# One reduction for the maxima of q and k in an attention kernel followed by two MoE layers

## What was changed

The two banks that take a chunk's projections of q and k become one PSUM tensor of two banks, and the arrays of their negated maxima lie side by side. One reduction over both replaces the two. Whoever waited for k's maxima, and the subtraction that waited for q's, now wait for this one instruction.

```diff
-            q_neg, k_neg, k_pos = ([small[:, (2 * n + i) * TILES:(2 * n + i + 1) * TILES] for i in range(2)]
-                                   for n in range(3))
-
-            ps_q = [pb(f"ps_q{i}") for i in range(2)]
-            ps_k = [pb(f"ps_k{i}") for i in range(2)]
+            neg = [small[:, 2 * i * TILES:2 * (i + 1) * TILES].rearrange("p (w t) -> p w t", w=2) for i in range(2)]
+            q_neg, k_neg = ([b[:, w, :] for b in neg] for w in range(2))
+            k_pos = [small[:, (4 + i) * TILES:(5 + i) * TILES] for i in range(2)]
+
+            ps_qk = [a.enter_context(nc.psum_tensor(f"ps_qk{i}", [P, 2, 512], F32)) for i in range(2)]
+            ps_q, ps_k = ([b[:, w, :] for b in ps_qk] for w in range(2))
...
-            q_max_done = sem("q_max_done")
...
-                            k_in, q_in = (b[r][:, 0:CT * FEAT].rearrange("p (g f) -> p g f", f=FEAT) for b in (ps_k, ps_q))
+                            both = ps_qk[r][:, :, 0:CT * FEAT].rearrange("p w (g f) -> p w g f", f=FEAT)
+                            q_in = both[:, 0, :, :]
                             top = q_neg[par][:, tiles_of(c)]
                             dve.wait_ge(proj_done, NC * i + c + 1)
-                            nc.vector.tensor_reduce(k_neg[par][:, tiles_of(c)], k_in, AX.X, ALU.max, negate=True,
+                            nc.vector.tensor_reduce(neg[par][:, :, tiles_of(c)], both, AX.X, ALU.max, negate=True,
                                                     apply_absolute_value=True).then_inc(k_max_done, 1)
-                            nc.vector.tensor_reduce(top, q_in, AX.X, ALU.max, negate=True,
-                                                    apply_absolute_value=True).then_inc(q_max_done, 1)
-                            dve.wait_ge(q_max_done, NC * i + c + 1)
+                            dve.wait_ge(k_max_done, NC * i + c + 1)
```

## The computation

```python
def phi(x):
    proj = einsum('bhsd,df->bhsf', x, w_phi)
    proj = proj - max(abs(proj), axis=-1, keepdims=True)
    return concatenate([exp(proj), exp(-proj)], axis=-1)
q_p, k_p = phi(q), phi(k)
kv = einsum('bhsf,bhsd->bhfd', k_p, v)
z = sum(k_p, axis=2)
num = einsum('bhsf,bhfd->bhsd', q_p, kv)
den = einsum('bhsf,bhf->bhs', q_p, z)[..., None] + 1e-06
x = num / den
...
```

## Baseline

| what | value |
|---|---|
| time, median of 3 runs | 1872.11 us (1869.73 to 1874.26) |
| profiled execution: its time | 1869.81 us |
| profiled execution: its span | 1868.2 us |
| busy PE, DVE, ACT, POOL | 95%, 61%, 41%, 21% of the span |
| stretch 80 to 250 us (attention): busy PE, DVE, ACT, POOL | 161.90, 141.58, 115.86, 39.44 of 170.00 us |
| granted TensorE clock in that stretch | 1.00 of full speed |

### Profiler output for the unedited kernel

How to read it: one execution, slowest core, us unless ns; L and a number is a source line. 1 busy time by engine, 2 the same in 40 slices (tenths; PEclk the granted TensorE clock), 3 DMA queues, 4 the chain that set the end, 5 groups by cost and what they waited for, 6 DMA issues and landing times. The chain is left out here.

```text
span 1868.2 us, 30416 instructions
## 1 busy us (share of the span) xinstructions
PE 1768.0 (95%) x9360; PEld 1421.7 (76%) x9361; DVE 1138.9 (61%) x1792; ACT 757.9 (41%) x1689; POOL 393.2 (21%) x516
## 2 busy tenths in 40 slices
PE   8999999996999999999999999999589999999997
PEld 7888888884777777777777777777468888888885
DVE  6888888885777777777777777676632222222222
ACT  6666766663444444444444444443111111111111
POOL 2222222221222222222222222200111221222121
PEclk9999999998999999999999999999889999999999
DMA  4434344432444343535353444410565115111510
GB/s 151 155 117 154 123 147 133 137 109 74 165 156 160 135 163 123 191 118 180 130 184 118 175 138 155 143 46 1 203 228 209 45 39 214 45 45 39 215 46 28
DMA packets 75924, 239.96 MB, mean 128 GB/s; under 512 B 9390, under 2 KB 9518, under 8 KB 70768
## 3 DMA queue, kind: packets, MB, share of 16 engines
q1 hardware_dynamic: 66928, 209.87, 32.2%
q0 software_dynamic: 8960, 29.63, 4.5%
HBM read 144.04 MB, written 96.21 MB: 129 GB/s over the span
## 5 line engine op out<-in xcount | busy, mean ns | idle before, releaser
L718 PE MATMUL ps_h<-x_hi,w_in_split 128*128 128x512 f32 x1152 | 389.5, 399 | 15.8 <-POOL x_lo L646 11.3
L732 PE MATMUL ps_y<-w_out_split,g_hi 128*128 128x512 f32 x1152 | 357.3, 391 | 11.7 <-DVE g_lo L934 11.7
L718 PEld LDWEIGHTS ps_h<-x_hi,w_in_split 128*128 128x128 f32 x1152 | 217.2, 189 | 93.8 <-issue 27.8
L677 POOL TENSOR_TENSOR e_split<-e_raw,e_split 128x512 fp32r<-128x512 f32 x128 | 165.5, 1293 | 578.2 <-ACT e_split L823 578.2
L732 PEld LDWEIGHTS ps_y<-w_out_split,g_hi 128*128 128x128 f32 x1152 | 214.6, 188 | 63.9 <-DVE g_lo L934 19.8
L817 ACT ACTIVATE angle<-angle,half_pi 128x512 f32<-128x512 f32 x144 | 104.3, 724 | 375.2 <-DVE angle L957 375.2
L718 PE MATMUL ps_h<-x_lo,w_in_split 128*128 128x512 f32 x576 | 225.6, 392 | 0.0
L732 PE MATMUL ps_y<-w_out_split,g_lo 128*128 128x512 f32 x576 | 224.5, 390 | 0.0
L1239 PE MATMUL ps_out<-w_sb,t_hi 128*128 x624 | 199.4, 400 | 1.8 <-DVE t_lo L1406 1.8
L1226 PE MATMUL ps_hid<-w_sb,r_hi 128*128 x624 | 175.6, 403 | 2.6 <-DVE r_lo L1386 1.7
L934 DVE TENSOR_TENSOR g_lo<-g,g_hi 128x512 fp32r<-128x512 f32 x144 | 130.6, 907 | 74.5 <-ACT g_hi L799 70.1
(11 more groups left out here) (167 smaller groups left out, 2928.3 us busy)
## 6 DMA issues: line engine op xcount, KB each, us to landing
expert_weights_split<-e_split SPq DMA_DIRECT2D x128, 512.0 KB, 3.8
w_sb<-expert_weights_split SPq DMA_DIRECT2D x40, 1024.0 KB, 5.9
e_raw<-in_moe_w SPq DMA_DIRECT2D x128, 256.0 KB, 3.0
vv<-in_v_pad SPq DMA_DIRECT2D x32, 640.0 KB, 3.9
place<-in_qk_t SPq DMA_DIRECT2D x16, 576.0 KB, 6.5
qk<-in_qk_t SPq DMA_DIRECT2D x16, 576.0 KB, 6.6
x_transposed<-room POOLq DMA_DIRECT2D x32, 288.0 KB, 6.1
place<-x_transposed SPq DMA_DIRECT2D x9, 1024.0 KB, 7.5
```

Of the source, the lines that this page charges most:

```text
L677: nc.gpsimd.tensor_tensor(e_split[f % 2][:, 1, :], e_raw[f % 2][:, :], e_split[f % 2][:, 0, :].bitcast(F32), ALU.subtract).then_inc(elo_do ...
L718: ins = nc.tensor.matmul(ps_h[bank(f)][:, :], w, x[:, c, :], start=(c == 0 and w is hi and x is x_hi), stop=(c == KD - 1 and w is lo))
L732: ins = nc.tensor.matmul(ps_y[j][:, :], x, wout_s[:, f, s, :], start=(f == 0 and n == 0), stop=(f == FT - 1 and n == 2))
```

## On the chip

Slower: a run takes 0.6% more time than it did.

The changed kernel takes 1883.76 us (median of 4 runs, 1880.5 to 1884.38) against 1871.62 us for the kernel before in the same comparison: a ratio of 1.006, with a 95% interval of 1.0043 to 1.0078. It is slower by about 12 us. Its profiled execution took 1884.29 us, with a span of 1882.7 us.

A forecast was written before the change was run, and what follows sets the result against it. Bound: a closed loop through DVE, ACT and PE, 13.16 us a turn. A 0.40 us delay less 0.15 us hidden leaves 0.25 us, +7.7 us over 31 turns: 1872.1 + 7.7 = 1879.8 us; predicted 1879.5, between 1873.5 and 1885.5.

The forecast's parts named there:

- the mechanism: Attention loop through DVE, ACT and PE: chunk 0's k maximum, which ACT waits for, comes about 0.40 us later.
- the slack: At the second `rden` in the attention loop: about 0.15 us of the 0.40 us delay is hidden behind PE.
- no slack at all: Case in the attention loop where none of the delay is hidden behind PE: 1884.5 us.
- The price of the joint reduction: On DVE: one reduction of 768 elements takes about 0.95 us, replacing two of 0.56 and 0.55 us.
- DVE's saving: About 0.15 us a chunk, worth nothing because DVE waits 0.40 us ahead of the first reciprocal anyway.
- the other side: Joint reduction streams faster, or PE's run is the firmer limit: whole delay fits in the slack, time stays at 1872 us.

## Looking back

### Why the prediction was right

The forecast was 1879.5 us, slower by some 8 us, and the change measured 1883.76 us against 1871.62 us, slower by 12.1 us. The direction and the mechanism were right, and one term, the slack, was put too high. The measured time lies nearer to the 1884.5 us that the prediction gave for no slack at all than to its own sum of 1879.8 us.

**The main cause.** ACT's exponentials of k in a pair's first chunk wait for that chunk's k maxima. Joined with q's, these maxima come 0.40 us later, and they lie on a closed loop: maxima, exponentials, denominators (`rden`), reciprocal, products, copy, numerators, denominators, reciprocal, products, next maxima. A turn of this loop, one for each pair of heads, went from 13.166 to 13.533 us, +0.367 us; times 31 turns that is 11.4 us of the measured 12.1 us. Two runs show that it is the first chunk and nothing else: with the joint reduction in chunks 1 and 2 only, the turn was 13.165 us and the kernel 1872.43 us; with it in chunk 0 only, 13.532 us and 1882.0 us.

**The lateness, not the joint instruction.** In the kernel before, with two reductions as ever but q's ahead of k's in the first chunk, k's maxima come 0.48 us later; the turn took 13.596 us and the kernel 1884.86 us. So the lateness alone brings such a loss. The two-bank tensor, the new order of the maxima and the wide read in two chunks of three were all in the run with the joint reduction in chunks 1 and 2 only, and cost nothing there.

**The price of the joint reduction** was put at 0.95 us, from two reductions of 0.56 and 0.55 us that start 0.48 us apart. It measured 0.951 us. By these means 384 more elements take 951 - 551 = 400 ns, or 1.042 ns an element. The Trainium skill, "Vector Engine (DVE) Microarchitecture Reference", section 5.2 (Measured stream behaviour on trn2), gives 1.0417 ns a column for built-in operations; the trace agrees for a reduction out of two PSUM banks.

**That DVE's saving is worth nothing** held, though its size, put at 0.15 us a chunk, was not right: it comes from adding the lengths of two reductions that overlap by 0.08 us. From the start of the first to the end of the second they take 1.03 us, and the subtraction behind them came 0.07 us sooner with the joint one. DVE waits ahead of its reciprocals, 42.1 us before and 55.6 us after in the stretch from 80 to 400 us, and the joint reduction in chunks 1 and 2 only gave a ratio of 1.0008 (0.9998 to 1.0018).

**The slack was the step that was mis-sized.** The prediction held that 0.15 us of the delay would hide behind PE, because the second `rden`, left to ACT alone, would have started 0.3 us after the first. The trace of the changed kernel shows that start without PE in the way: in one turn, PE's numerators end at 315.10 us, the first `rden` starts at 315.04 us and the second at 315.47 us, 0.43 us later and not 0.3 us. Before, the two took 0.90 us together in every other turn and 0.83 us in the turns between; after, 0.83 us in both. The trace of the kernel before thus held the 0.43 us already, in its turns of 0.83 us (0.83 - 0.40). So the slack was 0.07 us in one turn and none in the next, 0.035 us on average: 0.40 - 0.035 is 0.365 us a turn, and 0.367 us was measured; by kinds of turn, 0.33 us where there was slack and 0.41 us where there was none. With this term right the sum would have been 1872.1 + 31 x 0.365 = 1883.4 us.

**The floor on the other side.** PE's run and ACT's way ended together in the kernel before, so that a delay on ACT's way cost nearly all of itself while a gain there brought next to nothing. Letting the first exponential start without waiting for POOL's sign change took 0.320 us off the turn of the changed kernel (1872.88 us) and only 0.011 us off that of the kernel before (1868.98 us against 1870.71 us beside it; 0.3 us of that is the turns', the rest is open).

Not accounted for is the last 0.7 us between 31 turns and the medians; single runs of the changed kernel spread over 3.9 us.

### What to carry to other kernels

Joining two instructions delays the first result to the end of both, and it saves little where the two already overlapped (0.07 us a chunk here); before joining, ask who waits for the first result and whether that wait closes a loop. Where nobody waits for the half that used to come first, a join still has to free an engine that is the limit: here the loop did not wait for that half in two of three chunks, but DVE had idle time, and the join there brought nothing (1872.43 against 1871.93 us). Where two engines' ways end together, read the slack from a turn in which the other engine was out of the way, rather than guess it, and expect that a delay costs nearly all of itself while a gain brings next to nothing.

### What the runs showed of the hardware

Two ACT instructions in a row need not overlap. The exponentials of k in a pair's first chunk, 0.36 to 0.39 us long, start 0.25 to 0.27 us apart; the two `rden`, 0.40 us long and each behind semaphore waits of its own, start 0.43 us apart even where what the second waits for, the end of PE's numerators, had come 0.37 us before it started. The Trainium skill, "ScalarE: Activation LUTs", section "What ACT_TABLE_LOAD costs", says that activations back to back overlap by about 93 ns; the exponentials here overlap by 0.10 to 0.14 us, the `rden` not at all. That the waits between them are the reason was not tested.

A sign change of three values per partition on POOL, 0.20 us by itself, stood for 0.32 us on ACT's way: the first exponential began 1.31 us after the start of the joint reduction with the wait ahead of it and 0.99 us without, and no later instruction paid for the move.
